# Steps, mixes and weight pieces moved to other slots of a three-stage kernel on one core

## The edit

Fewer of the unread transposes are run in two places. The second half of chunk one's mixing moves into chunk one, and the `split` of the r input of a pair's first chunk moves from slot 14 of the chunk before to slot 3 of the chunk itself. The `pp` step of the second batch and `outA` of the third move by one slot. In the middle pairs the fifth to eighth early pieces move from slots 21, 26, 31, 36 to 27, 31, 35, 39. The semaphore between the two halves of mixing counts single tiles and no longer pairs of tiles. In phase two the `split` of an entry is listed ahead of the differences `t`, and these go one to an entry.

```diff
--- before.py
+++ after.py
@@ -69,7 +69,7 @@
 NG, NU = 2, 4
 NPROD = 7
 PIECES = 2 * 2 * NG * NU
-EARLY, FIRST_AT, EARLY_AT = 20, (23, 31, 38, 43), (1, 6, 11, 15, 21, 26, 31, 36)
+EARLY, FIRST_AT, EARLY_AT = 20, (23, 31, 38, 43), (1, 6, 11, 15, 27, 31, 35, 39)
 SLOTS_P = 3
 RW, RH = 11, 3
 MIX_AT = (9, 10, 12, 14)
@@ -77,7 +77,7 @@
 WEIGHTS_AFTER = {"pp": 4, "sm1": 2}
 
 
-IDLE_TURNS = {"first": 24, (0, "scores2"): 104, "k1": 24}
+IDLE_TURNS = {"first": 24, (0, "scores2"): 84, "k1": 4}
 
 
 FIRST, MIDDLE, LAST = range(3)
@@ -99,7 +99,7 @@
 
 
     if kind == FIRST:
-        third = batch_slots(15, 17, 20, 22, 23, 24, 25, 26, 28, 29, 31, 34, 36)
+        third = batch_slots(15, 17, 20, 22, 23, 24, 25, 26, 28, 29, 31, 35, 36)
         fourth = batch_slots(37, 38, 40, 42, 43, 44, 45, 46, 47, 49, 50, 53, 55)
     else:
         third = batch_slots(6, 8, 11, 13, 15, 16, 17, 19, 21, 23, 25, 28, 30)
@@ -107,7 +107,7 @@
     here = (3, {at: steps for at, steps in fourth.items() if at < CHUNKS * NSLOT})
     rest = (1, {at - CHUNKS * NSLOT: steps for at, steps in fourth.items() if at >= CHUNKS * NSLOT})
     if kind == FIRST:
-        second = {0: ("scores1",), 2: ("a",), 4: ("pv", "qA"), 5: ("qB",), 7: ("pp",), 9: ("scores2",),
+        second = {0: ("scores1",), 2: ("a",), 4: ("pv", "qA"), 5: ("qB",), 8: ("pp",), 9: ("scores2",),
                   10: ("sm1", "norm0"), 11: ("norm1",), 13: ("outA",), 14: ("outB",)}
         return [(1, second), (2, third), here]
     return [rest, (2, third), here] if kind == MIDDLE else [rest]
@@ -160,10 +160,14 @@
             items.append(("g", 3 * c, int(c == 2), 0))
         if not last_chunk:
 
-            at0 = (15, 15, 16, 16) if kind == FIRST and c == 0 else MIX_AT
+            at0 = (15, 15) if kind == FIRST and c == 0 else MIX_AT if c < 2 else MIX_AT[:3]
             for where, one in zip(at0, (("mix", 0), ("split", 0), ("mix", 1), ("split", 1))):
                 if at == where:
                     items.append(one + (c + 1,))
+        if kind == FIRST and c == 1 and at in (2, 4):
+            items.append(("mix" if at == 2 else "split", 1, 1))
+        if kind != FIRST and c == 0 and at == 3:
+            items.append(("split", 1, 0))
         if kind == FIRST and c == 0 and at in (1, 3):
             items.append(("mix" if at == 1 else "split", 1, 0))
         if kind == FIRST and c == 0 and at in (2, 4):
@@ -300,10 +304,10 @@
             items.append(("m2", g, pos, i))
             if g == 0 and e in TURN_AT and turns:
                 items += turns.pop(0)
-            if e < 2:
-                items += [("t", g, NU - 1, 2 * e), ("t", g, NU - 1, 2 * e + 1)]
             if e + RH < NPROD * NU:
                 items.append(("split", g, e + RH))
+            if e < NU:
+                items.append(("t", g, NU - 1, e))
             if ready:
                 items += ready.pop(0)
             if i == NU - 1 and pos == R11:
@@ -815,7 +819,7 @@
             h = int(step == "outB")
             dve.wait_ge(L.out_ps, 2 * n + h + 1)
             if mixes is not None:
-                dve.wait_ge(scaled_prev, mixes)
+                dve.wait_ge(scaled_prev, 2 * mixes)
             nc.vector.tensor_copy(x_cols(slot, 0, h), halves(L.reg[0])).then_inc(L.x_dve, 1)
 
     def segments(c, ft, shift):
@@ -844,15 +848,15 @@
                 last = nc.scalar.activation(mixed[:, ft, :].rearrange("p (a n) -> p a n", a=2),
                                             segments(c, ft, 1), ACT.Copy,
                                             scale=one_minus_mu[:, which, ft:ft + 1])
-            last.then_inc(scaled_prev, 1)
+                last.then_inc(scaled_prev, 1)
 
     def dve_mix(dve, C, c, which, batches, sides=(0, 1)):
 
         m = 2 * C + which
         x_ready(dve, batches)
         for side_ in sides:
-            dve.wait_ge(scaled_prev, 2 * m + side_ + 1)
             for ft in (2 * side_, 2 * side_ + 1):
+                dve.wait_ge(scaled_prev, CT * m + ft + 1)
                 out3 = mixed[:, ft, :].rearrange("p (a n) -> p a n", a=2)
                 last = nc.vector.scalar_tensor_tensor(out3, segments(c, ft, 0), mu[:, which, ft:ft + 1], out3,
                                                       ALU.mult, ALU.add)
@@ -1588,7 +1592,7 @@
 
                 sp.wait_ge(att.x_act, 2 * B)
                 sp.wait_ge(att.x_dve, 2 * B)
-                sp.wait_ge(scaled_prev, 4 * NCH)
+                sp.wait_ge(scaled_prev, 2 * CT * NCH)
                 sp.wait_ge(mix_ok, 4 * NCH)
                 pieces_stored(sp)
                 load_x2(0, 0)
```

## The program it belongs to

```python
# stage 1: attention through 32 packed rows per head (8 heads of 64)
p_packed = softmax(scale * p @ k.T) @ v
x = softmax(scale * q @ p_packed.T) @ p_packed     # then heads side by side: (8, 576, 512)
# stage 2: token shift and gated feed-forward
x_prev = x shifted by one token
xk = mu_k * x + (1 - mu_k) * x_prev
xr = mu_r * x + (1 - mu_r) * x_prev
k = relu(xk @ w_k)                                 # 512 -> 1024
x = sigmoid(xr @ w_r) * ((k * k) @ w_v)            # 1024 -> 512
# stage 3: token mixing of rank 32, then a feed-forward
u = x + (x.T @ U @ V).T
out = u + relu(u @ w_ch1) @ w_ch2                  # 512 -> 2048 -> 512
```

## Where the time went without the edit

| | |
|---|---|
| time, median of 3 runs | 1353.87 us (1352.18 to 1355.19) |
| profiled execution, its own time | 1356.26 us |
| its span in the profile | 1354.4 us |
| TensorE busy | 1317.4 us (97%) |
| VectorE busy | 955.6 us (71%) |
| ScalarE busy | 700.7 us (52%) |
| GpSimd busy | 227.9 us (17%) |
| mean granted TensorE clock | 0.989 |

### One profiled run, no edit

One profiled execution on the slowest core, in us unless ns is written; L12 is line 12 of the kernel. 1 busy time (PEld: TensorE's weight loads), 2 busy tenths in 40 slices (PEclk: granted clock), 3 DMA queues, 4 the chain that ended last, 5 costly groups with the idle time before them and its releaser, 6 DMA issues.

```text
span 1354.4 us, 21458 instructions
## 1 busy us (share of the span) xinstructions
PE 1317.4 (97%) x7666; PEld 1134.1 (84%) x7666; DVE 955.6 (71%) x1557; ACT 700.7 (52%) x1233; POOL 227.9 (17%) x328
## 2 busy tenths in 40 slices
PE   8899999989999999999999999999999999999997
PEld 7878787868887888888999999888888888888886
DVE  5886977776877876675568676847577576866557
ACT  4656555456555556543545554645355544645353
POOL 3712232323232103412002002000030002000000
PEclk9999999989999999999999999999999999999999
DMA  9646595738475612965878899787856886678766
GB/s 240 154 79 104 127 169 121 151 106 170 87 148 125 162 24 79 280 191 139 268 250 270 263 281 314 238 241 208 239 184 196 257 224 211 189 209 210 219 190 143
DMA packets 431577, 252.57 MB, mean 186 GB/s; under 512 B 311536, under 2 KB 350480, under 8 KB 431472
## 3 DMA queue, kind: packets, MB, share of 16 engines
q1 hardware_dynamic: 414768, 232.31, 64.6%
q0 software_dynamic: 10096, 17.78, 5.0%
q10 hardware_dynamic: 6608, 1.11, 0.5%
HBM read 201.25 MB, written 49.81 MB: 185 GB/s over the span
## 4 chain that ended last, share of the span: by engine, by line
PE 73%; DVE 6%; SPq 6%; DMA 2%; issue 2%; ACT 1%; POOL 0%; DVEq 0%; ACTq 0%
PE bank L1174 25%; PE bank L1260 25%; PE bank L919 8%; PE bank L905 6%; PE bank L884 6%; SPq L1446 4%; SPq L1584 1%; DMA w_parts<-early_out 1%; DVE mixed L857 1%; PE bank L1001 1%; PE bank L1073 1%; DVE kqT L763 1%; PE bank L709 1%; DVE xr_lo L876 1%; DMA x_scratch<-x 0%
## 5 line engine op out<-in xcount | busy, mean ns | idle before, releaser
L1260 PE MATMUL bank<-hid_parts,w_ring 128*128 128x512 f32 (+1 forms) x1680 | 352.6, 369 | 3.3 <-issue 2.2
L1174 PE MATMUL bank<-u_parts,w_ring 128*128 128x512 f32 (+1 forms) x1680 | 353.6, 368 | 0.8 <-DVE hid_raw L1219 0.8
L1260 PEld LDWEIGHTS bank<-hid_parts,w_ring 128*128 128x128 f32 x1680 | 303.9, 188 | 50.4 <-issue 10.8
L1174 PEld LDWEIGHTS bank<-u_parts,w_ring 128*128 128x128 f32 x1680 | 305.0, 188 | 40.3 <-issue 1.3
L1283 ACT ACTIVATE hid_parts<-hid_raw 128x512 fp32r<-128x512 f32 (+1 forms) x280 | 164.8, 589 | 139.4 <-PE bank L1260 138.4
L1289 DVE TENSOR_TENSOR hid_parts<-hid_raw,hid_parts 128x512 fp32r<-128x512 f32 (+1 forms) x280 | 179.8, 645 | 69.5 <-ACT hid_parts L1283 65.5
L905 PE MATMUL bank<-xk_hi,wk_hi 128*128 128x384 f32 x384 | 132.1, 344 | 0.8 <-DVE x L979 0.8
L905 PE MATMUL bank<-xk_lo,wk_hi 128*128 128x384 f32 x384 | 128.9, 336 | 0.0
L905 PE MATMUL bank<-xk_hi,wk_lo 128*128 128x384 f32 x384 | 128.9, 336 | 0.0
L919 PE MATMUL bank<-wv_hi,k_hi 128*128 128x512 f32 x288 | 113.5, 394 | 0.0
L939 ACT ACTIVATE square<-bank 128x384 f32<-128x384 f32 x96 | 47.0, 490 | 128.4 <-PE bank L905 102.5
(11 more groups left out here) (176 smaller groups left out, 1949.4 us busy)
## 6 DMA issues: line engine op xcount, KB each, us to landing
w_ring<-w_parts SPq DMA_DIRECT2D x560, 256.0 KB, 3.7
w_parts<-early_out SPq DMA_DIRECT2D x23, 896.0 KB, 5.0
x_scratch<-x SPq DMA_DIRECT2D x144, 64.0 KB, 2.0
kq_parts<-in_q SPq DMA_DIRECT2D x112, 72.0 KB, 2.4
w_parts<-piece_out SPq DMA_DIRECT2D x9, 896.0 KB, 4.7
kq_parts<-in_k SPq DMA_DIRECT2D x96, 72.0 KB, 4.4
x_tiles<-x_scratch SPq DMA_DIRECT2D x6, 1024.0 KB, 7.0
v_rows<-in_v POOLq DMA_DIRECT2D x41, 128.0 KB, 5.9
```

The lines of the kernel that those rows point to most:

```text
L1174: last = nc.tensor.matmul(to, wring[:, e % RW, ct, a, :], uc[:, pos, b, ct, 0:w], start=(pos in FRESH and ct == 0 and a == 0 and b == 0), ...
L1260: last = nc.tensor.matmul(role(st, j, BANK_OF[pos])[:, 0:w], wring[:, e % RW, j, a, :], hid[:, no % RH, b, 0:w], start=(pos in FRESH and i ...
```

## On the chip

New time over old: 0.9895, so faster.

The changed kernel takes 1339.32 us (median of 4 runs, 1337.33 to 1340.01) against 1353.03 us of the kernel before, measured beside it: 13.7 us less, a ratio of 0.9895 with a 95% interval of 0.988 to 0.991. The profiled execution took 1340.01 us with a span of 1338.2 us; that of before took 1356.26, which is 3.2 us above its median, so the two spans differ by 16.2 us and not by 13.7.

What follows compares the result with a forecast made beforehand. TensorE was taken to bound the kernel, 1317 of 1354 us busy. Gains of 7 + 4 + 5 + 2 + 1.5 + 0.5 = 20 us, less 3 for new waits, left 17: 1337 us, range 1331 to 1346.

Steps and rivals of the forecast that it cites:

- main cause: Middle pairs, fifth early piece moved six slots later: both r-group waits for ScalarE go, 7 us, plus 4 us of clock.
- phase two: Phase two's waits on VectorE, called small: 0.5 us won.
- the start: Fewer unread transposes: 2.0 us won where 104 turns become 84, 1.5 us where 24 turns lose 20.
- moved steps: r input's split and pp moved, cutting most of waits of 2.4 and 1.8 us; with smaller waits and clock, 5 us.
- new waits: Middle pairs, pieces five to eight four slots apart: ScalarE stalls again at slots 35 and 39; 3 us deducted.
- moving the pp step: pp moved one slot: most of the 1.8 us wait at L685 cut, within the 5 us term.
- the split of the r input moved off the pair's boundary: Split taken off VectorE ahead of the pair's first slots: most of the 2.4 us wait at L1001 cut.
- The strongest way to no gain: Closer pieces each stall ScalarE like the fifth, four places, 3.5 us wait and 2 us clock each: 22 us back, about 1356.

## Looking back

### Why the prediction was right, and where it was not

The forecast was 1337 us, in 1331 to 1346, faster. Measured were 1339.32 us against 1353.03. The main cause was named rightly and its terms came out near. The other terms did not: of the 17 us of gain that were forecast, 9 stood on phase two, on the start and on moved steps, and there the runs gave something else in each. That the total came within 2.3 us is in part luck.

- **Main cause: the fifth early piece of the phase-two weights stood in ScalarE's list before its data were there.** The forecast gave 11 us for the two waits of TensorE behind it and their clock, less 3 us for new waits, 8 in all. With the four pieces moved alone the kernel took 1344.70 us against 1352.49, 7.8 us less. With the fifth piece alone put back in the changed kernel it took 1345.74 against 1339.32, and TensorE's two waits for ScalarE, 6.6 us, were back. In the two traces the changed kernel's lead grows by 6.4 and 5.2 us at these two places. The piece's load is issued by GpSimd behind ten loads of v and its sums end at 273.56 us; ScalarE had come for it 3.4 us earlier, and behind it in ScalarE's list stood the relu that frees TensorE's bank. Six slots later the sums are done 9.7 us before ScalarE comes. The Trainium skill says the same of the order, in "PSUM — Partial Sum Buffer", section "Engine vs sequencer instructions": ScalarE's queue is strictly first in, first out. This trace agrees: the relu started at 275.19 us, right behind the piece that started at 274.33.
- **The step that failed by size: phase two, forecast at 0.5 us.** It is worth 4.1 us: with the old order of differences and splits put back the kernel took 1343.40 us. I had read only the waits for VectorE in the view of waits. The real row was the one that says "issue", 2.2 us in ten waits, one in each of the ten second products, where TensorE needs a split that stood behind two differences of 0.55 us each. The traces show some 0.5 us per product, twice the idle time that the row gives.
- **The step that failed at the start: 3.5 us for the unread transposes.** With the 40 unread transposes put back the kernel took 1339.70 us, the same as without. They had filled a wait: without them TensorE waits 1.76 us for VectorE. I had also priced them from one execution, in which 104 of them took 12.54 us; in another they took 11.57. The first chunk does begin 3.51 us earlier in the two traces, as forecast, but that is mostly chance: with the transposes put back it begins at 42.85 us, 1.0 us later than without and 2.5 us earlier than in the kernel before, which has just as many.
- **The step that failed in sign: moving the pp step, the transposes of the second batch's packed rows, by one slot.** It was counted as most of 1.8 us won, within a term of 5 us. It costs: with pp back in its old slot the kernel took 1334.80 us, 4.5 less. In the later slot its small copy stands in ScalarE's list behind a table load of 1.28 us and a sigmoid of 0.60 us, and TensorE waits 2.5 us; the matmuls behind that wait ran at half clock in the changed kernel's trace. The Trainium skill, in "ScalarE activation tables: per-element evaluation and per-set limits", section "What a function is on this engine", gives 1283 ns for a table load; the row agrees. The 1.8 us wait did go, but it is absent with pp in its old slot too.
- **Within the same term of 5 us: the split of the r input moved off the pair's boundary** was counted as most of 2.4 us with clock behind it. Put back, it made 1338.29 us, no difference that can be told. The wait did come back, 2.2 us, but without half-clock time.
- **The new waits of the closer pieces,** priced at 3 us as stalls of ScalarE, came at another engine. ScalarE does stand still for later pieces, 4.52 us before 292.94 and 5.41 us before 317.84, but TensorE never waits for it there. It waits 1.3 us at each of two places, 315.78 and 459.81 us, for packed rows from VectorE. The kernel before had 0 and 0.4 us there, and the kernel with the pieces alone moved 0.7 and 1.5. The strongest way to no gain, that each piece would stall TensorE as the fifth did, did not happen.

Of the 13.7 us, the pieces give 7.8 and phase two 4.1; the pp step takes 4.5 back. That leaves some 6 us, with the spread of all these medians in it, for what no run took apart: the second half of the first mixing moved, outA moved by a slot, the finer semaphore. In the traces two waits for VectorE are gone, 1.84 us at 68.03 and 0.93 us at 105.44, which the mixing or the semaphore may have to do with. For outA the traces show no gain: where the kernel before waited 1.33 us at 150.94, the changed one waits 1.88 us at 152.76, with a stretch at half clock behind it. What each is worth stays open.

### What to carry to other kernels

In a kernel whose engines walk one fixed list, look for the step that an in-order engine reaches before its data: the row to find is its idle time, and the cost is the wait of the busiest engine for something quite different behind it. The idle time alone is no cost: the kernel before has 6.42 us of it on ScalarE ahead of the fourth piece, at 251.52, with TensorE busy through all of 240 to 260 us. Move such a step later, past the load it needs, and check what stands before it in the new slot: a 0.27 us copy that slipped behind a table load cost 4.5 us. A row of many tiny waits with no named releaser, one per stage, deserves the same look as one long wait. And a row of waits whose sum stays the same can have moved: 1.84 us in the first pair became twice 1.3 in the middle pairs.

### What the runs showed of the hardware

The same wait does not always cost the same clock. In the changed kernel the 2.5 us wait for packedT is followed by time at 1.2 GHz in place of 2.4, and the stretch has a granted clock of 0.96:

```profile
60.00:100.00 40.00, 36.95 (x213) 28.66 (x213) 32.75 (x54) 18.80 (x29) 9.65 (x13) 0.96 0.40 79
```

With phase two's order put back, a change far from there, the same wait is 2.4 us and the clock stays at 2.4 GHz:

```profile
60.00:100.00 40.00, 36.65 (x221) 28.84 (x220) 33.62 (x56) 19.94 (x31) 9.77 (x13) 1.00 0.41 82
```

Near 209 us likewise: the kernel before had 0.83 over 205 to 215 us with 7.64 us busy, behind a wait of 2.4 us, and with the r input's split put back the stretch has 7.84 us busy at 1.00, with a wait of 2.2 us. So a half-clock stretch seen behind a wait of 2 to 2.5 us in one profile is not a price that taking the wait away is sure to win, and the difference of two single profiles can be off by a few microseconds: for the pieces alone the spans differ by 13.3 us, 1354.4 less 1341.1, where the medians differ by 7.8.
